# Channel transform of half the tokens, mirrored rows by transfers, and the deviation divided out behind the second product

### Which function is being tuned?

```python
x = attention(r, k, v, w, u)              # linear attention with decay, 16 (batch, head) pairs
def _moe_ref(x, w_ch1, w_ch2):            # the part that the change touches
    X = np.fft.fft(x, axis=1)             # over the 768 tokens
    X = np.fft.fft(X, axis=2)             # over the 384 channels
    mixed = np.real(X)
    u = x + mixed
    mu = np.mean(u, axis=-1, keepdims=True)
    var = np.mean((u - mu) ** 2, axis=-1, keepdims=True)
    un = (u - mu) / np.sqrt(var + 1e-06)
    ch = np.maximum(un @ w_ch1, 0.0) @ w_ch2   # 384 -> 1536 -> 384
    return u + ch
x = _moe2_ref(x, ...)                     # a gated second stage, 384 -> 1024, and over the tokens
```

### Which lines change?

The channel transform is made for frequencies 0 to 383 only, three token tiles, and for frequency 384 as a product with two columns of tokens (a row of its own). The channel table loses its row for channel 0 (the mean part), so that the product comes out centred, and gains two columns; one of them gives the mean. VectorE adds to it x less its mean, which was made while the transform ran, so the transposed tile is centred but not divided. ScalarE stores the full rows (MX, and MR for frequency 384); SyncE writes them to DRAM, turns their order by a transfer from DRAM to DRAM, and loads them back as MY, which VectorE adds to the second half of x with channels reversed. Variance and its power are taken while the chunk runs, and the sum of the second product is multiplied by it when it is added to x, for all four chunks. GpSimd casts w1 and w2 earlier, orders the low pieces otherwise, and casts the weights of the second stage once the rows of batch 1 are added, not once its transform is made. The first hidden block of chunks 0 and 2 orders its matmuls so that those on UTL come last. Banks of the accumulator are dealt out anew; memory layout, semaphores and banks are left out here.

```diff
...
@@ -368,22 +390,20 @@
         def token_tables(c, x):
-            n = NK if c < TT else HALF // 2
-            at = (2 * c + x) * n if c < TT else 2 * TT * NK + (2 * (c - TT) + x) * n
-            return both(slice(at, at + n))
+            at = (2 * c + x) * NK
+            return both(slice(at, at + NK))
...
-            at = TABLE - (KD - q) * D
-            return both(slice(at, at + D))
-        def frequencies(rows, g, mirrored):
...
-            apart = ODD - 1 if mirrored else ODD
-            pairs = PS[rows, g:g + 2, :].rearrange("p x n -> p (x n)")[:, 0:2 * apart].rearrange("p (two m) -> p m two", two=2)
-            return pairs[:, HALF // 2:0:-1, :] if mirrored else pairs[:, 0:HALF // 2, :]
+            at = TABLE - (KD - q) * DW
+            return both(slice(at, at + DW))
+        def frequencies(rows, g):
+            pairs = PS[rows, g:g + 2, :].rearrange("p x n -> p (x n)")[:, 0:2 * ODD].rearrange("p (two m) -> p m two", two=2)
+            return pairs[:, 0:NT // 2, :]
         def by_two(ap):
             return ap.rearrange("p (m two) -> p m two", two=2)
...
                     sp.wait_ge(s_low, n - 1)
                 sp.dma_start(RAW[:, n % 2, :], w[:, at:at + PIECE]).then_inc(s_raw[n % 2], 16)
+            def store_mixed(b):
+                sp.wait_ge(s_mx, (b + 1) * TT)
+                sp.dma_start(mixed[b, 0:HALF, :].rearrange("(c p) d -> p c d", c=TT), MX[b][:, :, :]).then_inc(s_mirror, 16)
+                sp.wait_ge(s_mr, b + 1)
+                sp.dma_start(mixed[b, HALF:HALF + 1, :], MR[b][:, :]).then_inc(s_mirror, 16)
+            def turn_rows(b):
+                sp.wait_ge(s_mirror, b * 48 + 32)
+                to = turned_rows[b, :, :].rearrange("(c p) d -> c p d", c=TT)
+                rows_of = mixed[b, 1:HALF + 1, :].rearrange("(c p) d -> c p d", c=TT)
+                sp.dma_start(to[:, :, :], rows_of[:, P - 1::-1, :]).then_inc(s_mirror, 16)
+            def load_mirrored(b):
+                sp.wait_ge(s_mirror, (b + 1) * 48)
+                sp.dma_start(MY[b][:, :, :], turned_rows[b, :, :].rearrange("(c p) d -> p c d", c=TT)).then_inc(s_my, 16)
             sp.dma_start(UCOL[:, :], ucol).then_inc(s_bonus, 16)
             for q in range(2):
...
             load_v(5)
-            for n in range(2, first_pieces):
+            for n in range(2, 6):
+                load_piece(n)
+            store_mixed(0)
+            load_piece(6)
+            turn_rows(0)
+            load_piece(7)
+            load_mirrored(0)
+            for n in range(8, first_pieces):
                 load_piece(n)
             for q in range(6, NPAIR):
                 sp.wait_ge(s_y, q - 1)
                 load_kw(q)
                 load_r(q)
                 load_v(q)
+            store_mixed(1)
+            turn_rows(1)
+            load_mirrored(1)
             for n in range(first_pieces, len(pieces)):
                 if n == first_pieces:
                     sp.dma_start(GCOL[:, :], g_ln).then_inc(s_vec, 16)
-                    sp.wait_ge(s_fb, B * NC)
+                    sp.wait_ge(s_fb, B * TT)
                     sp.dma_start(BROW[:, :], b_sg.broadcast_to([P, S])).then_inc(s_vec, 16)
                 load_piece(n)
             for b in range(B):
...
@@ -543,9 +596,10 @@
                 for q in range(2, 4):
                     level(q, lev)
+            pool.wait_ge(s_y, 1)
+            pool.dma_start(W1H[:, :], w1).then_inc(s_cast_w1, 16)
             pool.wait_ge(s_y, 3)
-            pool.wait_ge(s_xl, 1)
-            pool.dma_start(W1H[:, :], w1).then_inc(s_cast1, 16)
+            pool.dma_start(W2H[:, :], w2).then_inc(s_cast_w2, 16)
             pool.wait_ge(s_xl, NC // 2)
             for q in range(4, 6):
                 decays(q, 0)
@@ -553,23 +607,22 @@
                 level(q, 0)
             for n in range(3):
                 low_piece(n)
-            pool.dma_start(W2H[:, :], w2).then_inc(s_cast1, 16)
-            first_deviation(0)
             for q in range(4, 6):
                 level(q, 1)
-            for n in range(3, 6):
-                low_piece(n)
+            low_piece(3)
+            low_piece(4)
             for q in range(4, 6):
                 level(q, 2)
+            low_piece(5)
             low_piece(6)
-            low_piece(7)
             for lev in range(3, NLEV):
                 for q in range(4, 6):
                     level(q, lev)
-                if lev == 3:
-                    first_deviation(1)
-                low_piece(5 + lev)
-            low_piece(first_pieces - 1)
+                low_piece(4 + lev)
+            for n in range(10, first_pieces):
+                low_piece(n)
+            for n in range(2):
+                first_deviation(n)
             for q in range(6, NPAIR):
                 decays(q, 0)
...
@@ -577,12 +630,12 @@
                     level(q, lev)
             for g in range(NC // 2):
                 fold(1, g)
-            for n in range(2, 2 * B):
-                first_deviation(n)
-            pool.wait_ge(s_fb, B * NC)
+            first_deviation(2)
+            pool.wait_ge(s_u, B * 3)
             for w_, high_, _, _ in weights[2:]:
                 pool.dma_start(high_[:, :], w_).then_inc(s_cast2, 16)
+            first_deviation(3)
             for n in range(first_pieces, len(pieces)):
...
@@ -718,15 +771,38 @@
                 for g, (q, x, rows) in enumerate(groups):
                     act.wait_ge(s_fa, b * 4 + (g + 1))
                     if g == 2:
-                        act.wait_ge(s_al, b * 8 + 4)
-                    act.copy(by_two(AH[b][rows, q, 0:HALF]), frequencies(rows, token_bank[b] + g, False)).then_inc(s_ah, 1)
-                    if x:
-                        act.activation(by_two(AH[b][rows, q, HALF:S]), frequencies(rows, token_bank[b] + g, True), ACT.Identity, scale=-1.0
-                                       ).then_inc(s_ah, 1)
-                    else:
-                        act.copy(by_two(AH[b][rows, q, HALF:S]), frequencies(rows, token_bank[b] + g, True)).then_inc(s_ah, 1)
+                        act.wait_ge(s_al, b * 4 + 2)
+                    act.copy(by_two(AH[b][rows, q, 0:NT]), frequencies(rows, token_bank[b] + g)).then_inc(s_ah, 1)
                     if b == 0:
                         attend(("tokens", g + 1))
+            def centre_x(b, t):
+                act.wait_ge(s_xmv, b * TT + (t + 1))
+                if b == 0:
+                    act.wait_ge(s_fa, 4)
+                else:
+                    act.wait_ge(s_ut, 2 * b * TT)
+                act.activation(UN[:, t, :], x_at(b, t), ACT.Identity, bias=MV[:, 1, t, 0:1], scale=-1.0).then_inc(s_nx, 1)
+            def keep_middle(b):
+                act.wait_ge(s_fr, b + 1)
+                act.copy(MC[0:1, TT:TT + 1], PS[0:1, middle_bank[b], D:D + 1]).then_inc(s_mc, 1)
...
+                    act.wait_ge(s_mx, b * TT)
+                    act.copy(MC[:, t:t + 1], PS[:, channel_banks[b][t], D:D + 1]).then_inc(s_mc, 1)
+                act.wait_ge(s_mc, (b + 1) * (TT + 1))
+                for t in (2, 0, 1):
+                    act.activation(MX[b][:, t, :], PS[:, channel_banks[b][t], 0:D], ACT.Identity, bias=MC[:, t:t + 1]).then_inc(s_mx, 1)
             def high_u(n, t):
...
             transform_high(0)
+            for t in range(TT):
+                centre_x(0, t)
             attend(("channels", 0))
             for n in range(CHUNKS):
                 if n % 2 == 0:
                     if n:
+                        for t in range(TT):
+                            centre_x(1, t)
                         transform_high(1)
+                    keep_middle(n // 2)
                     for t in range(TT):
                         high_u(n, t)
+                    keep_mixed(n // 2)
                     if n == 0:
-                        attend(("channels", 4))
+                        attend(("channels", 6))
                 relu_chunk(n)
...
@@ -959,42 +1041,71 @@
             def transform_low(b):
                 for g, (q, x, rows) in enumerate(groups):
-                    dve.wait_ge(s_ah, b * 8 + (2 * g + 2))
+                    dve.wait_ge(s_ah, b * 4 + (g + 1))
                     if g == 2:
-                        dve.wait_ge(s_al, b * 8 + 4)
-                    dve.tensor_tensor(by_two(AL[b][rows, q, 0:HALF]), frequencies(rows, token_bank[b] + g, False),
-                                      by_two(AH[b][rows, q, 0:HALF].bitcast(F32)), ALU.subtract).then_inc(s_al, 1)
-                    dve.scalar_tensor_tensor(by_two(AL[b][rows, q, HALF:S]), frequencies(rows, token_bank[b] + g, True), -1.0 if x else 1.0,
-                                             by_two(AH[b][rows, q, HALF:S].bitcast(F32)), ALU.mult, ALU.subtract).then_inc(s_al, 1)
+                        dve.wait_ge(s_al, b * 4 + 2)
+                    dve.tensor_tensor(by_two(AL[b][rows, q, 0:NT]), frequencies(rows, token_bank[b] + g),
```

(230 more changed lines are left out.)

16 lines of the change are left out of this document (11 added, 5 removed).

### What does the profiler show before the change?

How to read it: one execution, slowest core, us unless ns; L and a number is a source line. 1 busy time by engine, 2 the same in 40 slices (tenths; PEclk the granted TensorE clock), 3 DMA queues, 4 the chain that set the end, 5 groups by cost and what they waited for, 6 DMA issues and landing times.

```text
span 448.7 us, 10471 instructions
## 1 busy us (share of the span) xinstructions
PE 413.3 (92%) x4352; PEld 392.7 (88%) x4352; DVE 259.6 (58%) x521; ACT 164.7 (37%) x334; POOL 154.6 (34%) x173
## 2 busy tenths in 40 slices
PE   1777977989999999999998999999999999999997
PEld 1666967878998989988988999999899999899997
DVE  5969466789543286443466143211599574598562
ACT  3689254434521565322312112111357121456110
POOL 2989203769910265003302076500107000016000
PEclk9969697998999999999999999999999999999999
DMA  8990008374212300000006755200000001000002
GB/s 271 416 375 7 3 19 327 87 270 136 75 34 103 133 1 4 1 1 1 1 0 211 316 138 141 76 0 1 0 1 0 1 1 72 35 1 0 2 15 90
DMA packets 10702, 37.80 MB, mean 84 GB/s; under 512 B 1440, under 2 KB 3232, under 8 KB 9888
## 3 DMA queue, kind: packets, MB, share of 16 engines
q1 hardware_dynamic: 9648, 24.16, 16.6%
q0 software_dynamic: 1008, 12.99, 7.3%
HBM read 34.78 MB, written 2.36 MB: 83 GB/s over the span
## 4 chain that ended last, share of the span: by engine, by line
PE 66%; issue 16%; POOL 8%; DVE 5%; ACT 2%; DMA 1%; SPq 0%; POOLq 0%; DVEq 0%; ACTq 0%
PE PS L1210 19%; PE PS L1212 18%; PE PS L1211 18%; PE PS L1238 4%; POOL R L489 3%; PE PS L1292 3%; POOL WP L474 2%; DMA R<-r_dram 1%; POOL W1L L505 1%; PE PS L1303 1%; PE PS L1400 1%; DVE KW L878 1%; PE PS L1270 1%; DVE UN L996 1%; DVE UTL L1001 1%
## 5 line engine op out<-in xcount | busy, mean ns | idle before, releaser
L1038 DVE SCALAR_TENSOR_TENSOR HL<-PS,HH 128x384 fp32r<-128x384 f32 x48 | 26.6, 557 | 93.9 <-ACT HH L745 93.9
L745 ACT ACTIVATE HH<-PS 128x384 fp32r<-128x384 f32 x48 | 23.5, 489 | 101.3 <-PE PS L1212 101.3
L1210 PE MATMUL PS<-UTH,W1H 128*128 128x384 f32 x144 | 50.6, 351 | 2.9 <-DVE UTL L1001 2.9
L1210 PE MATMUL PS<-W2H,HH 128*128 128x384 f32 x144 | 50.3, 349 | 0.0
L1212 PE MATMUL PS<-UTH,W1L 128*128 128x384 f32 x144 | 48.9, 340 | 0.0
L1211 PE MATMUL PS<-UTL,W1H 128*128 128x384 f32 x144 | 48.7, 339 | 0.0
L1212 PE MATMUL PS<-W2H,HL 128*128 128x384 f32 x144 | 48.7, 338 | 0.0
L1211 PE MATMUL PS<-W2L,HH 128*128 128x384 f32 x144 | 48.6, 337 | 0.0
L489 POOL TENSOR_TENSOR R<-R,WP 128x384 f32<-128x384 f32 x40 | 38.7, 970 | 9.4 <-ACT UR L659 4.3
L878 DVE TENSOR_TENSOR KW<-KW,WP 128x384 f32<-128x384 f32 x40 | 32.1, 806 | 12.7 <-PE PS L1238 12.3
L1210 PE MATMUL PS<-SGH,ZH 128*128 128x384 f32 x96 | 32.1, 334 | 0.0
(11 more groups left out here) (148 smaller groups left out, 1023.5 us busy)
## 6 DMA issues: line engine op xcount, KB each, us to landing
KW<-kw_dram SPq DMA_DIRECT2D x6, 768.0 KB, 6.1
RAW<-w_dram SPq DMA_DIRECT2D x12, 384.0 KB, 3.3
R<-r_dram SPq DMA_DIRECT2D x8, 384.0 KB, 5.8
V<-v_dram SPq DMA_DIRECT2D x8, 288.0 KB, 6.6
W1H<-w_dram POOLq DMA_DIRECT2D x1, 2304.0 KB, 8.4
W2H<-w_dram POOLq DMA_DIRECT2D x1, 2304.0 KB, 10.0
SGH<-w_sgt_dram POOLq DMA_DIRECT2D x1, 2304.0 KB, 12.7
RAW<-w_sgt_dram SPq DMA_DIRECT2D x6, 384.0 KB, 3.3
```

Source lines behind the costliest of these rows:

```text
L745: act.activation(HH[:, f % HSLOT, :], hidden_bank(n, f), ACT.Relu).then_inc(s_hh, 1)
L1038: dve.scalar_tensor_tensor(HL[:, f % HSLOT, :], hidden_bank(n, f), 0.0, HH[:, f % HSLOT, :].bitcast(F32), ALU.max, ALU.subtract).then_inc( ...
L1210: pe.matmul(dst, lh, rh, start=start, stop=False)
```

### How long did it take before?

| | us |
|---|---|
| median of three runs | 448.23 (446.36 to 449.56) |
| the profiled execution, its own time | 450.75 |
| its span in the trace | 448.7 |
| mean granted TensorE clock | 0.973 of full |
| TensorE busy, matmul | 413.3 (92%) |
| VectorE busy | 259.6 (58%) |
| ScalarE busy | 164.7 (37%) |
| GpSimd busy | 154.6 (34%) |

### What did the forecast say?

TensorE was taken to bound the kernel, its queue full where the change acts until the normalisation chain ends last. Sum: 448.2 - 9.7 (both transforms) + 1 (given back) = 439.5 us, range 434.5 to 445.

### Did it help?

The kernel now needs 1.2% less time.

| | before | after |
|---|---|---|
| median of the runs compared | 447.3 us (446.18 to 449.56) | 441.94 us (440.81 to 443.25) |
| ratio to before | | 0.988 (95% interval 0.9847 to 0.9914) |
| span in the trace, granted clock | 448.7 us, 0.973 | 441.2 us, 0.973 |
| forecast | | 439.5 us, 434.5 to 445 |

A forecast was written before the change was run, and what follows sets the result against it.

The forecast's parts named there:

- The queue's term: Channel transforms: TensorE drops 27 matmuls and adds 6, 21 x 0.18 = 3.7 us less work a batch.
- The chain's term: Channel product to first hidden matmul: without statistics and power, hidden starts 4.7 us earlier in batch 1, 5 in batch 0.
- What was given back: ScalarE's six more copies before each batch's first relu, VectorE's wide adds and statistics in the first chunk: 1 us in all.
- "over ten microseconds" of slack: Stores, turned rows and reload: over ten microseconds in batch 0, about a hidden block's slack in batch 1.
- The danger: Sync queue's one order: late reload stops VectorE, relu, TensorE; pieces starve GpSimd; 12 us gives 452 us; slower 0.07.

### Why the forecast had the direction and most of the gain, and what it missed

**Main cause of the measured outcome.** The kernel is 5.4 us faster (441.94 against 447.3 us) because TensorE's queue, which is full there, has 21 matmuls fewer in each of the two channel transforms, and because the chain that those matmuls used to hide was shortened at the same time. With a quicker turning transfer the changed kernel takes 437.39 us, 9.9 us under the kernel before; with the 21 matmuls then put back in each batch it took 445.43 us, and with mean, variance and power put back ahead of the transposes 443.51 us. So either half taken back costs most of the gain (8.0 and 6.1 us), and the two add up to more than the whole: each pays in full only with the other. A further 4.6 us (441.94 against 437.39 us) was lost in the first MLP chunk, to what was queued behind the turning transfer, which kept 3 of 16 DMA engines busy.

**The queue's term was right.** The forecast priced a matmul by the distance of starts, near 0.18 us, and not by its 0.34 us latency: 3.7 us a batch. With the matmuls put back, batch 1 showed 3.7 us between the same two points, and the kernel took 8.0 us more for both. The Trainium skill, page "TensorE: Matmul & The Clock Gate", section "Back-to-back issue gap", gives columns / 2.4 + 2.5 ns for a single isolated gap at full clock, by which an estimate for 386 columns is 163 ns. The trace has more, 0.176 us for these pairs of weight load and matmul, and the trace was used.

**The chain's term was right too.** The first hidden matmul was forecast 4.7 us earlier in batch 1 and 5 in batch 0, over the queue's 3.7 us because the statistics, the power and the normalisation left the path. From the first channel matmul to the first hidden one batch 1 went from 13.0 to 8.0 us, and the hidden block of batch 0 started 6.4 us earlier (99.19 to 92.76). Of that 6.4 us, 0.25 us was there before the first channel matmul, and 0.7 us is a wait of TensorE for an attention tile of VectorE at 85.5 us, which the changed kernel does not show in its profile but shows, 1.6 us long, in the profile with the quick turn; some 5.5 us is left, against 5 forecast.

**What was given back was mis-sized: 1 us forecast, 5.2 us in the trace.** The forecast gave VectorE's and ScalarE's extra work as the price, and counted "over ten microseconds" of slack for store, turn and reload in batch 0. The first cost at most 0.7 us, as worked out below: with the quick turn VectorE was busy 11.66 of 12 us in the first chunk, and TensorE never stood in that window. The second looked only at who reads the reloaded rows, and that reader was indeed not late in batch 0 (landed near 112.7 us, read at 124.9). What the sum lacked is what is queued behind the turn: it was put at nothing. The turn took 10.7 us, and the weight piece issued 1.4 us behind it took 10.3 us in place of 3.4; GpSimd stood 5.6 us in front of the attention's fourth update of the queries, and TensorE 3.4 us, followed by more than 3 us at half clock.

The accounts for the stretch from the first hidden matmul of batch 0 to the first channel matmul of batch 1: it took 127.1 us before and 132.3 us after. 3.4 us of the difference is the stop. The clock makes 1.7 us: by the windows, 114 to 118 us lost 1.7 us of full-clock time (3 x 0.50 + 0.20) and 141 to 145 us 1.7 us (4 x 0.43), and before the change 100 to 104 us lost 1.7 us (3 x 0.46 + 0.31). Without stop and clock loss the stretch is 125.4 us before and 125.5 us after. With the quick turn it took 126.1 us, at full clock throughout, and with only the weight pieces moved ahead of the slow turn 127.4 us, of which 1.7 us is lost clock. So what VectorE's and ScalarE's added work cost here lies between nothing and 0.7 us, and the rest of the loss went with the late weight piece and the clock.

Part of the nearness of 439.5 to 441.94 us is two errors against each other: a loss of 4.6 us that was not in the sum, and with the quick turn a gain of 9.9 us where 8.7 was forecast.

**The danger was named, and its size was not.** The strongest way to be slower was said to be the sync queue's single order of mirror transfers and weight pieces, at 12 us: a late reload of the mirrored rows stops VectorE and then TensorE, and late pieces starve GpSimd. The second half of it is the path that the time took, at 4.6 us by the run with the quick turn, over a third of the price. The first half did not reach TensorE: in batch 1 VectorE waited 3.9 us for the reloaded rows (at 252.4 us), but TensorE did not wait, and behind the second transform the changed kernel and the one with the quick turn took the same 208.2 us. The forecast had the danger as an unlikely whole and not as a small likely part; worked out from the order of the queue (a piece directly behind the turn, with an update of the attention behind the piece), it belonged in the sum.

**Why the turn is slow.** Written as 3 groups of 128 rows it took 10.7 us, with the DMA engines at a share of 0.20 near its end. Written as 48 groups of 8 rows, with the same 576 KB, the same 1,536-byte rows and the order of the groups left out, it took 4.4 us, and the kernel 437.39 us. The Trainium skill, page "DMA: Bandwidth & Descriptors", section "Why a DMA increments its semaphore by 16 and not by 1", says that a transfer uses the largest number of engines, up to 16, that divides the size of the slowest dimension of both access patterns: 3 for 3 groups, 16 for 48. The trace agrees: 3/16 is 0.19, and the share was 0.20. The shorter groups also change the order in which rows are read; that was not tested apart from the number of groups. A second run left the turn slow and only moved pieces in the sync queue, so that the piece that GpSimd needed was ahead of it; it took 438.73 us, 3.2 us less, with the output unchanged, so most of the loss came from what was queued behind the turn.

**What stays open.** Why the second stretch of half clock (141 to 145 us) came, and whether the slow turn has to do with it. At that place TensorE has the same idle time of 1.41 us in all five profiles with the change, ahead of the same 48 attention matmuls. The clock fell behind it in three: the changed kernel, the one with the pieces moved (137 to 141 us), and the one with the quick turn and the chain put back (139 to 143 us). It stayed full in two: the quick turn alone, and with the matmuls put back. In the kernel before the idle time there is 1.0 us, with no fall. So the 1.7 us of that stretch cannot be laid to the turn. The profiles also differ by up to 2.7 us ahead of any changed work (the first matmul of the first token transform starts at 68.3 to 71.0 us in three kernels that are alike up to there), so only the medians carry the verdicts. A further 1.3 us of the profiled spans' difference lies behind the second transform and was not looked into.

### What carries over to other kernels?

In this kernel, removing work from the engine that bounds a stage paid in full only where the chain hidden behind it was shortened in the same change; price both, by the distance of starts for the queue and by the timeline for the chain. A transfer that is not urgent itself can still hold what is issued after it into the same queues: ask of each new transfer how many engines its outermost dimension gives it, what is behind it in the queue, and what is behind that on the engine that waits. If it must be slow, issue the urgent pieces first.

### What did the runs show of the hardware that had not been expected?

- A DRAM-to-DRAM transfer of 576 KB in rows of 1,536 bytes took 10.7 us with an outermost dimension of 3 and 4.4 us with one of 48; a 384 KB load issued 1.4 us behind the first landed after 10.3 us, one 1.7 us behind the second after 4.2 us, and 3.4 us is usual.
- TensorE's clock fell to half for 3 us or more behind stops of quite different lengths: 3.4 us in one piece (0.50 at 114 to 117 us in the changed kernel), 2.3 us (0.50 from 232 us with the chain put back), and 0.56 and 1.16 us shortly after each other (0.54 at 100 to 103 us in the kernel before). Not each time: a stop of 2.3 us at 91 to 93 us with the chain put back left the clock at 1.00, and behind one and the same idle time of 1.41 us it fell in three profiles of five.
- A product with 2 stationary columns took the queue as long as one with 128: the six matmuls of the middle row started 0.17 to 0.19 us apart.
